# Half of the attention interleaved with the feed-forward on one Trainium2 core

### What is the reference?

```python
# attention: q, k, v of shape (2, 8, 768, 64); per row a local window and 24 block summaries
k_sum = k.reshape(B, H, nb, 32, D).max(axis=3)
v_sum = v.reshape(B, H, nb, 32, D).mean(axis=3)
scores = concat(mask(scale * q @ k.T, |i - j| < 16), scale * q @ k_sum.T + log(32))
x = softmax(scores) @ concat(v, v_sum)          # then rows (1536, 512)
# feed-forward, 512 -> 2048 -> 512
h = x @ w_in
x = (h * sigmoid(1.702 * h)) @ w_out
# routed experts, one of 8 for each row
e = argmax(x @ w_gate)
out = gate * (relu(x @ w1[e]) @ w2[e])
```

### What does the change do?

Only the 12 groups of the first batch (`FAST`) run ahead of the feed-forward. The groups of the second batch run one to two steps (a "tick") within the steps of the first two feed-forward chunks, between a step's hidden matmuls and the projection: context and scores in even steps, transposes of the weights and of the queries in odd ones, on two PSUM banks (6 and 7). The keys of the second batch are turned in steps 0 to 2, in half tiles; its block sums come from rows that GpSimd has added in pairs. The block sums of the first batch follow the scores of groups 0 to 2 and are copied straight into the windows. The feed-forward's weights are no longer kept: four slices are held, and each chunk loads them again. The gate's transposes of the first chunk move behind the projections. The loops of the feed-forward are written out.

```diff
+    AHEAD = 4
+    FAST = GB
+    DEEP = 2 * TPC
...
+        KEY_BANKS = (3, 5, 1)
...
+        def tick(n):
+            return FAST + n // 2
+
+        def context_group(n):
+            g = tick(n) - 4
+            return g if n % 2 == 0 and n < 2 * NF and DEEP <= g < G else None
+
+        def score_group(n):
+            g = tick(n) - 2
+            return g if n % 2 == 0 and n < 2 * NF and FAST <= g < G else None
+
+        def turn_group(n):
+            g = tick(n) - 3
+            return g if n % 2 == 1 and n < 2 * NF and DEEP < g < G else None
+
+        def query_group(n):
+            g = tick(n) - 1
+            return g if n % 2 == 1 and n < 2 * NF and FAST <= g < G else None
+
+        LATE_KEYS = {0: 3, 1: 4, 2: 5}
+        SUMS_SLOT = 5
+
+        def late_bank(at):
+            return 4 if at == ST // 2 else 6
+
+        TURN_SLOTS = {NF + 1 + i: i for i in range(TPC)}
+        LOGIT_SLOT = NF + 6
...
 # SyncE: loads
+            def load_weights(n):
+                f = n % NF
+                if n >= AHEAD:
+                    sp.wait_ge(wil_ok, n - AHEAD + 1)
+                sp.dma_start(wi[:, n % AHEAD, :, :], wi_src[:, :, f * P:(f + 1) * P]).then_inc(w_landed[n % AHEAD], 16)
...
+            load_q(1)
+            for n in range(ST // 2):
+                load_values(n)
             load_q(2)
...
 # GpSimd
+            def add_rows(n):
+
+                buf = n - ST // 2
+                pool.wait_ge(v_in[buf], 32)
+                pool.tensor_tensor(vst[:, buf, :, 0:D], vst[:, buf, :, 0:D], vst[:, buf, :, D:2 * D],
+                                   ALU.add).then_inc(va_ok, 1)
...
 # ScalarE
+                if 3 <= i < 3 + RING:
+
+                    act.wait_ge(vs_ps, ST)
+                    act.wait_ge(pads, 1)
+                    act.copy(vwin[LOC:KEYS, i - 3, :], ps[0:NSUM, 7, :]).then_inc(sums_ok, 1)
...
 # TensorE
+            def late_keys(n, half):
+                at = ST // 2 + 2 * (n - ST // 2) + half
+                pe.wait_ge(k_in[n - ST // 2], 32)
+                if at == ST // 2:
+                    pe.wait_ge(pt_ok, DEEP)
+                else:
+                    pe.wait_ge(kt_sb, 2 * at)
+                    pe.wait_ge(ktv_sb, 2 * at)
+                transposes(late_bank(at), lambda h: kst[:, n - ST // 2, 4 * half + h, :], H // 2).then_inc(kt_ps, 1)
...
+            for i in range(FAST):
...
+                scores(i, 1 + i % 2)
+                if i >= 3:
+                    after(pe, pt_ok, i - 4)
+                    turn_weights(i - 3, 3 + (i - 3) % 2)
+                if i >= 4:
+                    after(pe, xlo_ok, i - 5)
+                    context(i - 4, 5 + (i - 4) % 2)
+                if i + 2 < FAST:
+                    query(i + 2, 0)
+                if i < ST // 2:
+                    values(i)
+
+            def hidden(n):
+                u, c = n % 2, n // NF
+                pe.wait_ge(wil_ok, n + 1)
+                after(pe, gf_ok, n - 1)
...
+                if n % NF == 0:
+                    pe.wait_ge(xlo_ok, min((c + 1) * CH // QG, G))
...
+            def beside(n):
...
+                if context_group(n) is not None:
+                    g = context_group(n)
+                    pe.wait_ge(pt_ok, g + 1)
...
+                    context(g, 7)
+                if score_group(n) is not None:
+                    scores(score_group(n), 6)
+                if turn_group(n) is not None:
+                    g = turn_group(n)
+                    pe.wait_ge(xlo_ok, g)
+                    turn_weights(g, 7)
+                if query_group(n) is not None:
...
+                    query(g, 6)
+                if n in LATE_KEYS:
+                    late_keys(LATE_KEYS[n], n == 0)
...
+            def step(n):
+                c, f = divmod(n, NF)
+                if n < STEPS:
+                    hidden(n)
+                beside(n)
...
+                if n >= 1:
+                    project(n - 1, 1 - n % 2, f == 1, f == 0)
...
+                behind(n)
...
+            late_keys(LATE_KEYS[0], 0)
+            for n in range(STEPS + 1):
+                step(n)
```

More of the change, by code:

```diff
@@ L129, in attention_gelu_ffn_routed_experts @@
         rs = sba("rs", [P, 2, PAIRS])
+        gap = sba("gap", [P, RAW_AT - ATTN_WORDS])
+        wi = sba("wi", [P, AHEAD, KD, P])
+        wo = sba("wo", [P, AHEAD, DM])
         attn.close()
[L131 to L145, removed]
         early.close()
@@ L218, in bcast, with turned_keys @@
             return ap.unsqueeze(axis).broadcast_to(shape)
[L220 to L226, removed]
+        KEY_BANKS = (3, 5, 1)
         assert ST == 6 and B == 2
-        def turned_keys(n, r, e):
+        def turned_keys(n, r, e, bank, pairs):
@@ L232, in turned_keys @@
             at = PAD + n * STRETCH
[L233 to L243, removed]
@@ L245, in attention_gelu_ffn_routed_experts @@
-        LAST_BANKS = (6, 0, 1, 4)
[L247 to L260, removed]
+            count = len(pairs)
@@ L318, in _ @@
[L318 to L328, removed]
+            load_q(4)
@@ new lines, in _ @@
+            load_q(5)
+            for i in range(FAST):
+                if i + 6 < FAST + RING:
+                    load_q(i + 6)
+                if RING <= i:
+                    load_window(i)
+                if i in (2, 4, 6):
+                    load_keys(ST // 2 + i // 2 - 1)
+                if i in (3, 5, 7, 9):
+                    load_weights((i - 3) // 2)
+                if i == 8:
+                    sp.dma_start(wg[:, :, :], w_gate.rearrange("(k p) e -> p k e", p=P)).then_inc(wg_landed, 16)
@@ L331, in load_raw1 @@
+            for n in range(ST // 2, ST):
+                load_values(n)
             def load_raw1(e, half):
@@ L340, in load_raw2, with store_rows @@
                                  ).then_inc(raw2_in[half], 16)
-            for c in range(NC_):
-                if c == NC_ - 1:
+            def store_rows(c):
+                sp.wait_ge(x2a_ok, 2 * (c + 1))
+                sp.wait_ge(x2v_ok, 2 * (c + 1))
+                for a in range(TPC):
+                    t = TPC * c + a
+                    sp.dma_start(x2_dram[t * P:(t + 1) * P, :], x2[:, a, :]).then_inc(x2_st, 16)
+            for n in range(STEPS):
+                if n + AHEAD < STEPS:
+                    load_weights(n + AHEAD)
+                if context_group(n) is not None and context_group(n) + RING < G:
+                    load_window(context_group(n) + RING)
+                if query_group(n) is not None and query_group(n) + RING < G:
+                    load_q(query_group(n) + RING)
+                if n in (NF + 1, 2 * NF + 1):
+                    store_rows(n // NF - 1)
+                if n == STEPS - NF + 8:
                     sp.wait_ge(first_known, 1)
@@ L351, in _ @@
                         load_raw2(e, half)
[L352 to L356, removed]
+            store_rows(NC_ - 1)
             sp.wait_ge(meta_ok, 1)
@@ new lines, in keys_of, with subtract_max, normalise @@
+                pool.tensor_copy(kcat[:, u, :, LOC:KEYS], ksum[:, g // GB, :, :]).then_inc(kc_ok, 1)
+            def subtract_max(g):
+                u = g % 2
+                pool.wait_ge(mx_ok, g + 1)
+                by = by_act(g)
+                pool.tensor_tensor(sc[:, u, by:, :], sc[:, u, by:, :], bcast(mx[:, u, by:], 2, [P, PAIRS - by, KEYS]),
+                                   ALU.add).then_inc(sub_ok, 1)
+            def normalise(g):
+                u = g % 2
+                pool.wait_ge(rs_ok, g + 1)
+                after(pool, tp_ps, g - 1)
+                pool.tensor_tensor(pn[:, u, :, :], ex[:, u, :, :], bcast(rs[:, u, :], 2, [P, PAIRS, KEYS]),
+                                   ALU.mult).then_inc(pn_ok, 1)
@@ L435, in _ @@
+            def add_rows(n):
[3 more added lines that the diff above has]
+                                   ALU.add).then_inc(va_ok, 1)
             keys_of(0)
             keys_of(1)
[L438 to L463, removed]
-                    pool.tensor_copy(vwin[LOC:KEYS, slot, :], vsum[LOC:KEYS, b, :]).then_inc(sums_ok, 1)
-                    pool.wait_ge(sums_ok, b * RING + slot + 1)
@@ L467, in _ @@
-            groups(pool, group)
+            for i in range(FAST):
+                subtract_max(i)
+                if i >= 1:
+                    normalise(i - 1)
+                if i + 2 < FAST:
+                    keys_of(i + 2)
+            normalise(FAST - 1)
+            for n in range(2 * NF):
+                if score_group(n - 1) is not None:
+                    subtract_max(score_group(n - 1))
+                if query_group(n) is not None:
+                    keys_of(query_group(n))
+                if score_group(n - 1) is not None:
+                    normalise(score_group(n - 1))
+                if n in (1, 2, 3):
+                    add_rows(ST // 2 + n - 1)
@@ L564, in keys @@
                 for e in range(2):
-                    dst, src = turned_keys(n, 0, e)
```

(291 more changed lines are left out.)

345 lines of the change are left out of this document (135 added, 210 removed).

### What does the profiler show before the change?

The page is one execution under the profiler, slowest core; times in us unless marked ns, Lnnn a source line. Parts: engine busy times, 40 slices in busy tenths (PEclk is TensorE's granted clock), DMA queues, the critical chain, the costliest instruction groups (busy, mean ns, idle before and its releaser), DMA issues.

```text
span 603.2 us, 10187 instructions
## 1 busy us (share of the span) xinstructions
PE 563.7 (93%) x3106; PEld 460.0 (76%) x3107; DVE 318.7 (53%) x516; ACT 272.1 (45%) x504; POOL 143.1 (24%) x206
## 2 busy tenths in 40 slices
PE   4999998999999999999999999689899999999893
PEld 3567886788888888888888887567788888888672
DVE  6676776544545344555435756773828222158621
ACT  3478887444445434444434456334435122246420
POOL 3377882000000000000000011401715212136611
PEclk9999999999999999999999999888899999999898
DMA  7976778300001000000100520108814511127100
GB/s 195 237 154 143 179 182 287 123 1 0 0 0 70 0 1 1 0 0 13 58 2 1 218 78 0 71 17 314 313 54 179 175 35 52 35 67 261 60 18 24
DMA packets 62703, 54.55 MB, mean 90 GB/s; under 512 B 33679, under 2 KB 49039, under 8 KB 62672
## 3 DMA queue, kind: packets, MB, share of 16 engines
q1 hardware_dynamic: 60112, 46.56, 25.2%
q0 software_dynamic: 2560, 7.61, 3.6%
HBM read 47.86 MB, written 7.08 MB: 91 GB/s over the span
## 4 chain that ended last, share of the span: by engine, by line
PE 86%; DVE 4%; DMA 3%; ACT 2%; issue 2%; SPq 1%; POOL 0%; DVEq 0%; ACTq 0%; POOLq 0%
PE ps L1096 69%; PE ps L1090 7%; PE ps L1142 3%; DMA qst<-in_q_dram 2%; PE ps L1117 2%; PE ps L1205 2%; PE ps L1163 2%; DMA kst<-in_k_dram 1%; PE ps L1154 1%; DVE onehot L875 1%; DVE w1s L1041 1%; SPq L270 1%; ACT w1s L717 1%; DVE hT_lo L939 1%; PE ps L1338 0%
## 5 line engine op out<-in xcount | busy, mean ns | idle before, releaser
L1096 PE MATMUL ps<-w1s,xs_hi 128*128 (+1 forms) x240 | 78.8, 411 | 3.4 <-DVE xs_lo L934 3.4
L485 POOL COPY gix<-gather_ix 128x1 int32 (+1 forms) x17 | 11.2, 661 | 286.9 <-DVE gather_ix L921 260.2
L1096 PE MATMUL ps<-xhi,wi_hi 128*128 128x512 f32 x192 | 76.2, 397 | 1.3 <-DVE wi_lo L789 1.3
L1096 PE MATMUL ps<-wo_hi,g_hi 128*128 128x512 f32 x192 | 75.7, 394 | 0.4 <-DVE g_lo L845 0.4
L1096 PE MATMUL ps<-xhi,wi_lo 128*128 128x512 f32 x192 | 74.9, 390 | 0.0
L1096 PE MATMUL ps<-wo_hi,g_lo 128*128 128x512 f32 x192 | 74.8, 390 | 0.0
L1096 PE MATMUL ps<-xlo,wi_hi 128*128 128x512 f32 x192 | 74.8, 389 | 0.0
L1096 PE MATMUL ps<-wo_lo,g_hi 128*128 128x512 f32 x192 | 74.7, 389 | 0.0
L843 DVE TENSOR_TENSOR gf<-ps,sig 128x512 f32<-128x512 f32 x48 | 33.2, 691 | 60.6 <-ACT sig L636 60.6
L636 ACT ACTIVATE sig<-ps 128x512 f32<-128x512 f32 x48 | 28.7, 599 | 74.7 <-PE ps L1096 74.6
L1096 PEld LDWEIGHTS ps<-w1s,xs_hi 128*128 128x128 f32 x240 | 46.1, 197 | 12.9 <-issue 3.8
(11 more groups left out here) (193 smaller groups left out, 1055.7 us busy)
## 6 DMA issues: line engine op xcount, KB each, us to landing
over_xhi<-in_moe_w_dram SPq DMA_DIRECT2D x10, 1024.0 KB, 4.9
over_xlo<-in_moe_w_dram SPq DMA_DIRECT2D x20, 512.0 KB, 4.7
vwin<-in_v_dram SPq DMA_DIRECT2D x20, 192.0 KB, 3.4
kst<-in_k_dram SPq DMA_DIRECT2D x6, 512.0 KB, 5.1
qst<-in_q_dram SPq DMA_DIRECT2D x48, 64.0 KB, 3.1
vst<-in_v_dram SPq DMA_DIRECT2D x6, 512.0 KB, 4.7
x_rows<-x SPq DMA_DIRECT2D x12, 256.0 KB, 2.5
wi<-in_moe_w_in_dram SPq DMA_DIRECT2D x1, 2560.0 KB, 10.6
```

The lines of the kernel that those rows point to most:

```text
L1096: last = pe.matmul(dst, lhs[x], rhs[y], start=start and i == 0, stop=stop and i == 2)
```

### What were the times without the change?

| what | value |
|---|---|
| time, median of 3 runs | 603.77 us (603.28 to 603.98) |
| the profiled execution's own time | 604.89 us |
| its span in the profile | 603.2 us |
| PE busy | 563.7 us (93%) |
| DVE busy | 318.7 us (53%) |
| ACT busy | 272.1 us (45%) |
| POOL busy | 143.1 us (24%) |
| mean granted clock of TensorE | 0.979 |
| chain that ended last | PE 86%, DVE 4%, DMA 3% |

### Faster or slower?

Run time went up by 2.3%.

The kernel became slower: median 617.86 us (615.04 to 618.07, 4 runs) against 603.52 us (601.95 to 603.98) before; the ratio is 1.0231, 95% interval 1.0196 to 1.0266. The forecast was 600.6. The profiled execution took 617.84 us with a span of 616.0 us, 12.8 more than the span before.

A forecast was written before the change was run, and what follows sets the result against it. TensorE was taken to bound the kernel on both sides of the cut. Feed-forward start 52.5, plus 40.3 of absorbed work, plus 5 for waits and changes, less the former start 101.0, gave -3.2 us: 600.6 us, range 594.5 to 607.5.

The forecast's parts named there:

- the move hides no TensorE time: Attention and feed-forward: TensorE is full in both, a group costs 2.52 us, so only idle time around it can be saved.
- reloading the weights is off the path: Feed-forward: loading the weights again for each chunk costs no time, since the DMA queues rest there.
- the start of the feed-forward at 52.5 us: Hand-over: first scores at 17.4, about 31 us of TensorE work to 48.4, plus 2 and 2, against 101.0 before.
- TensorE's work in the first batch: Groups 0 to 11: 12 scores, 9 weight transposes, 8 contexts, 10 queries and 6 block sums, about 31 us.
- 2 us for waits: First batch, ahead of the feed-forward: an allowance of 2 us on top of TensorE's work.
- 2 for the low part of group 7: Hand-over: 2 us until the low part of group 7 is stored and the feed-forward can start.
- 5 us for all waits and changes in the steps: Feed-forward steps: 5 us for late-key waits in the first three and changing between kinds of matmul in some 32.
- 40.3 us of work: Absorbed by the feed-forward: 12 groups 30.2, leftover contexts and transposes 4.0, late key transposes 3.2, three block sums 2.9.
- changing between kinds of matmul: Feed-forward, some 32 steps: a cost counted within the 5 us that also covers waits for late keys.
- The forecast's rival: Inserted blocks share two banks: 0.3 us TensorE wait in each of 32 steps costs 9.6, giving 610; slower had 0.28.

### Why was the prediction wrong?

**The main cause.** The kernel is 14.3 us slower because TensorE, which sets the time, was made to wait for the other engines and ran at half clock behind the two longest waits. In the traces the gate's transposes behind the last projection come 10.6 us later (386.39 against 375.76), and up to there TensorE stands still 10.6 us more: between 27 and 110 us it waited 12.9 us (5.3 in the same stretch before), at 190 to 207 us 2.1 more, and ahead of 27 us 0.9 more than before. Its busy time up to there is 360.8 us in both kernels: two hidden passes of twelve matmuls at half clock cost some 4.6 us, and about as much was saved elsewhere, the largest part on the block sums, whose matmuls were busy 13.4 us before and 8.6 after. With VectorE's splits put later, GpSimd's adds held back until the late keys are stored, and the copies of the block sums into the windows given to VectorE, and nothing else changed, the kernel took 606.45 us, 11.4 us less than the 617.86 of the change as it came and 0.37% above the kernel before (0.09 to 0.65%). So the waits and the clock behind them carry most of the slowdown, and moving the groups gained nothing measurable.

**Right: the move hides no TensorE time.** The forecast held that TensorE is full on both sides, so a moved group is paid for in full. A pair of steps with a group in it took 13.5 us, against 10.8 for its 48 matmuls without one: 2.7 for the group, against 2.52 in the old attention. The 42.7 us by which the feed-forward started earlier were given back in it. Right too was that reloading the weights is off the path: TensorE's matmuls waited for none of these loads, ScalarE for one (1.3 us).

**Wrong: the start of the feed-forward at 52.5 us.** The forecast summed TensorE's work in the first batch and added 2 us for waits and 2 for the low part of group 7. It started at 58.27. The first scores came earlier than assumed (15.6, not 17.4), but TensorE's own work from there took 33.9 us, not 31 (the first scores took 2.03 us where later ones took 1.05, and half a tile of late keys stands ahead of the first hidden pass), and the waits were 8.8 us, not 4: 4.6 for ScalarE, which copied the window sums behind each turn's exponentials; 3.9 for low parts that VectorE wrote late, since its in-order program sat 1.58 and 1.25 us ahead of the first weight splits until ScalarE had made the high parts; 0.3 at issue. The step that failed was to take the shared turns as bound by TensorE after two other engines had been given new work in them. With VectorE's two splits moved alone the kernel took 611.49 us, 6.4 less; with the copies of the block sums into the windows left out, eight groups took 20.7 instead of 24.55 us.

**Wrong: 5 us for all waits and changes in the steps.** The term for 40.3 us of work and 5 of waits came out as 53.4. The waits in the steps were 6.2 us: 3.4 and 0.2 for the copies of the late keys, 0.6 ahead of the second batch's block sums, and, in the first steps of the second chunk, 1.55 and 0.6 where the first chunk's gate transposes waited until ScalarE had copied the softmax weights out of the bank that both use. The half clock cost 4.6. The forecast had no term for the clock at all. With TensorE given idle transposes in the two longest waits, the granted clock stayed at 1.00 and the kernel took 613.93 us, 3.9 less, with more work to do. The remaining 2.3 us or so fit the 2.7 against 2.52 in each of twelve pairs of steps, which the forecast had put down to changing between kinds of matmul; no run isolated it.

**The forecast's rival** was a wait of 0.3 us in each of 32 steps, giving 610. The time did end on that side, but not that way: the usual pair of steps has no wait, and nearly all is lost in the turns and steps around the hand-over. Waits for a shared bank did come, but few and long: the 3.4 us for the copies of the late keys, whose half tiles follow each other in bank 6, and the 1.55 and 0.6 us at 190 to 207 us in bank 7.

**Not settled.** The part behind the feed-forward, whose work is the same, took 2.2 us longer in the profiled execution, with TensorE busy 208.1 us in it against 202.9; over the traces of the variants with unchanged input to the experts, the stretch from the last gate transposes to the last matmul ranged from 216.9 to 221.6 us (219.0 before). The granted clock there differs from trace to trace; no run isolated it.

### What carries over to other kernels?

Work moved beside a stage that already fills the limiting engine took its time with it (2.7 us a group, 2.52 before); only the idle time at the old place could be won, so count that first. Then list what the change adds to each in-order engine at the joint, because a split that is harmless in the steady state delays everything queued behind it when its input is not there yet. And price a wait of TensorE with the clock behind it: here the two longest waits, 3.1 and 3.4 us, were followed by passes that took 2.3 and 2.4 us more.

### What did the runs show of the hardware?

- TensorE's granted clock fell from 1.00 to 0.50 (2.4 to 1.2 GHz) in waits of 3.1 and 3.4 us without a matmul, and came back only some 6.8 us later (an estimate from the clock in half-microsecond windows: 56.2 to 63.0 and 73.3 to 80.1); with dummy transposes in both gaps it stayed at 1.00. Shorter waits for the late keys were followed by a fall too: 2.26 us with GpSimd's adds held back (a hidden pass of 4.4 us) and 2.11 us with all three waits taken away (4.1 us). But not each wait is: without the copies of the window sums, one of 3.35 us at the same place was followed by a hidden pass of 2.92 us. And in four of the five variants it fell behind the 32 small gate-logit matmuls at 219 to 227 us, without a wait (a pass of 4.4 us), where in the change itself and with VectorE's splits moved alone it did not (2.87).
- VectorE's subtraction of two tensors of 128x512 took 0.69 us alone and 1.39 and 1.77 beside GpSimd's tensor operations; with GpSimd's adds moved away from it, the second took 0.68. The Trainium skill, "GPSIMD Engine Reference", section 1 (Specifications), says that GpSimd's memory interface is shared with VectorE and contended by VectorE's instructions with two such inputs; the trace agrees.
- With exponentials and sigmoids in the same steps, ScalarE loads its function table twice for every group. From its timeline after:

```profile
185.60 1.28 ACT L622 ACT_TABLE_LOAD   x1
186.89 0.61 ACT L622 ACTIVATE ex<-sc 128x480 f32<-128x480 f32 x1
187.51 1.28 ACT L681 ACT_TABLE_LOAD   x1
```

There are 27 such loads against 3 before, some 31 us more on ScalarE, and in a usual pair of steps TensorE doesn't notice. The Trainium skill, "ScalarE: Activation LUTs", section "What ACT_TABLE_LOAD costs", gives about 1283 ns for a load and 1380 ns more for a drain. The load agrees with the 1.28 us here; no drain of that size stands beside it in these rows, where the next activation starts 1.29 us after the load began. That these loads cause the 1.55 us wait at 191 us is only argued from their place ahead of the copy that TensorE waited for; no run took them away.
